# The branch products of the second phase, each computed in two halves of 256 tokens in one bank

**Profiler page.** The page is one execution under the profiler, slowest core; times in us unless marked ns, Lnnn a source line. Parts: engine busy times, 40 slices in busy tenths (PEclk is TensorE's granted clock), DMA queues, the critical chain, the costliest instruction groups (busy, mean ns, idle before and its releaser), DMA issues.

```text
span 1498.1 us, 21379 instructions
## 1 busy us (share of the span) xinstructions
PE 1456.9 (97%) x8368; PEld 1176.9 (79%) x8368; DVE 873.4 (58%) x1442; ACT 520.6 (35%) x893; POOL 125.5 (8%) x118
## 2 busy tenths in 40 slices
PE   5899999999999999999999999999999999999999
PEld 4677887878878788787788778888888888888887
DVE  6888888888888888888887872121212122122211
ACT  3344445454454444445444341211112121211211
POOL 6641000000000000000001930000000000000000
PEclk9999999999999999999999999999999999999999
DMA  7331102012020111201101310101010110101000
GB/s 232 86 106 36 64 22 71 23 42 69 23 71 21 43 52 41 71 22 43 50 8 57 105 35 29 51 6 56 0 56 14 42 41 15 56 0 56 14 14 28
DMA packets 38078, 70.14 MB, mean 47 GB/s; under 512 B 4224, under 2 KB 4224, under 8 KB 38016
## 3 DMA queue, kind: packets, MB, share of 16 engines
q1 hardware_dynamic: 38016, 69.22, 14.4%
HBM read 51.38 MB, written 17.83 MB: 46 GB/s over the span
## 4 chain that ended last, share of the span: by engine, by line
PE 86%; DVE 9%; ACT 3%; issue 1%; DMA 1%; DVEq 0%; SPq 0%; ACTq 0%
PE pair L329 28%; PE pair L330 28%; PE pair L331 28%; DVE gsum L716 2%; DVE gsum L713 2%; PE pair L371 1%; DVE gsum L719 1%; PE pair L343 1%; DVE gsum L709 1%; DVE probs_t L664 1%; ACT g_hi L507 1%; ACT expo L529 1%; ACT expo L527 1%; DVE row_sum L641 1%; DMA k_sb<-k_dram 1%
## 5 line engine op out<-in xcount | busy, mean ns | idle before, releaser
L329 PE MATMUL pair<-x_hi,win_hi 128*128 128x512 f32 x1152 | 457.4, 397 | 21.2 <-DVE gsum L719 11.7
L330 PE MATMUL pair<-x_hi,win_lo 128*128 128x512 f32 x1152 | 452.1, 392 | 0.0
L331 PE MATMUL pair<-x_lo,win_hi 128*128 128x512 f32 x1152 | 451.2, 392 | 0.0
L329 PEld LDWEIGHTS pair<-x_hi,win_hi 128*128 128x128 f32 x1152 | 217.8, 189 | 76.7 <-DVE gsum L719 16.3
L331 PEld LDWEIGHTS pair<-x_lo,win_hi 128*128 128x128 f32 x1152 | 217.8, 189 | 47.0
L330 PEld LDWEIGHTS pair<-x_hi,win_lo 128*128 128x128 f32 x1152 | 217.9, 189 | 44.9
L329 PE MATMUL pair<-g_hi,wout_hi 128*128 128x512 f32 x576 | 227.3, 395 | 2.2 <-DVE g_lo L676 2.2
L507 ACT CAST g_hi<-gsum 128x512 fp32r<-128x512 f32 x144 | 89.3, 620 | 401.1 <-DVE gsum L719 379.4
L331 PE MATMUL pair<-g_lo,wout_hi 128*128 128x512 f32 x576 | 227.1, 394 | 0.0
L330 PE MATMUL pair<-g_hi,wout_lo 128*128 128x512 f32 x576 | 227.0, 394 | 0.0
L765 DVE TENSOR_TENSOR branch_max<-pair,first_branch 128x512 f32<-128x512 f32 x54 | 37.4, 692 | 298.3 <-PE pair L331 280.5
(11 more groups left out here) (73 smaller groups left out, 1342.6 us busy)
## 6 DMA issues: line engine op xcount, KB each, us to landing
q_sb<-q_dram SPq DMA_DIRECT2D x36, 256.0 KB, 3.3
k_sb<-k_dram SPq DMA_DIRECT2D x36, 256.0 KB, 3.8
v_sb<-v_dram SPq DMA_DIRECT2D x36, 256.0 KB, 2.9
out_dram<-stage SPq DMA_DIRECT2D x36, 256.0 KB, 2.0
y_scratch<-stage SPq DMA_DIRECT2D x32, 256.0 KB, 2.1
y_raw<-y_scratch SPq DMA_DIRECT2D x32, 256.0 KB, 3.3
raw<-w_out_dram SPq DMA_DIRECT2D x22, 256.0 KB, 2.9
raw<-w_max_dram SPq DMA_DIRECT2D x18, 256.0 KB, 2.6
```

The lines of the kernel that those rows point to most:

```text
L329: pe.matmul(ps, w_hi, x_hi_, start=start, stop=False)
L330: pe.matmul(ps, w_lo, x_hi_, start=False, stop=False)
L331: return pe.matmul(ps, w_hi, x_lo_, start=False, stop=stop)
```

**Old kernel.**

| what | value |
|---|---|
| median of 3 runs | 1499.1 us |
| the profiled execution: its own time | 1499.88 us |
| the profiled execution: its span in the trace | 1498.1 us |
| TensorE matmul, busy | 1456.9 us, 97% of the span, 8368 matmuls |
| TensorE weight load, busy | 1176.9 us, 79%, 8368 loads |
| VectorE, busy | 873.4 us, 58% |
| ScalarE, busy | 520.6 us, 35% |
| GpSimd, busy | 125.5 us, 8% |
| chain that ended last | TensorE 86%, VectorE 9%, ScalarE 3% |
| mean granted TensorE clock | 0.994 |

**Reference program.**

```python
scores = scale * np.matmul(q_c, k_c.transpose(0, 1, 2, 4, 3))   # chunks of 64 tokens
...                                                             # softmax
out = np.matmul(attn, v_c)                                      # x: 4608 x 512

h = x @ w_in                                                    # 512 -> 2048
g = np.maximum(h, 0.0) + np.log1p(np.exp(-np.abs(h)))
y = g @ w_out                                                   # 2048 -> 512

h = np.maximum(np.maximum(y @ w1, y @ w2), y @ w3)              # 512 -> 768, three times
out = h @ w_out                                                 # 768 -> 512
```

**Change tried.** In `max_tile` each branch product is computed for tokens 0 to 255 and then for tokens 256 to 511. Each half runs through all four `kt`, with the same weights, into its half of the same bank. A new helper issues the three matmuls of a half. The start flag is set on the first matmul of the first half alone, the waits on `y_split` stand in the first half alone, and `branch_ready` is still raised once for a branch, behind the last matmul of the second half. The branch matmuls go from 36 of 512 columns to 72 of 256 for each `m` (3 branches x 4 `kt` x 3 for each half), over all tiles from 1944 to 3888. The output products are as before.

```diff
+            def half_product(ps, w_hi, w_lo, x_hi_, x_lo_, start, stop):
+                pe.matmul(ps, w_hi, x_hi_, start=start, stop=False, skip_group_check=True)
+                pe.matmul(ps, w_lo, x_hi_, start=False, stop=False, skip_group_check=True)
+                return pe.matmul(ps, w_hi, x_lo_, start=False, stop=stop, skip_group_check=True)
+
...
-                        for kt in range(KT):
-                            if m == 0 and j == 0:
-                                pe.wait_ge(y_split, KT * t + kt + 1)
-                            w = slice(P * kt, P * kt + P)
-                            mm = product(max_ps[m % 2][j], wm_hi[u][:, w], wm_lo[u][:, w],
-                                         x_hi[:, kt], x_lo[:, kt], kt == 0, kt == KT - 1)
+                        for c in range(2):
+                            half = slice(TOK // 2 * c, TOK // 2 * c + TOK // 2)
+                            for kt in range(KT):
+                                if m == 0 and j == 0 and c == 0:
+                                    pe.wait_ge(y_split, KT * t + kt + 1)
+                                w = slice(P * kt, P * kt + P)
+                                mm = half_product(max_ps[m % 2][j][:, half], wm_hi[u][:, w],
+                                                  wm_lo[u][:, w], x_hi[:, kt, half],
+                                                  x_lo[:, kt, half], kt == 0 and c == 0,
+                                                  kt == KT - 1)
                         mm.then_inc(branch_ready, 1)
```

**Forecast.** TensorE was taken to bound the second phase; 1499 us plus 33 us for 1944 added matmuls at 17 ns and 1 us at the first tile made 1533, called 1535 us, range 1500 to 1615.

**Outcome.** Run time went up by 1.6%.

The changed kernel takes 1521.16 us (median of 4 runs, 1520.32 to 1521.67) against 1497.9 us of the kernel before (4 runs): the ratio is 1.0159, with a 95% interval from 1.0143 to 1.0175, 23.3 us more. The profiled execution has a span of 1518.5 us.

What follows compares the result with a forecast made beforehand.

Steps and rivals of the forecast that it cites:

- TensorE bounds the phase, so what is added there is added to the time: Second phase: TensorE busy 200.00 us of 200, so whatever the change adds on it reaches the end nearly whole.
- The extra belongs to the matmul and not to its columns: Branch products: time left over beyond 213 ns of columns is a cost of the instruction; halves start every 124 ns.
- The rival that two halves take what one whole took: Branch products: the 17 ns go with the columns, so the kernel stays at about 1500 us; chance 0.10.
- 17 ns for each matmul: Second-phase branch products: 230 ns between starts less 213 ns of columns, paid for 1944 more matmuls, 33 us.
- The load hides behind 107 ns: Branch halves: the weight load must fit behind 107 ns of columns; its 190 ns record is partly latency.
- The other branch of the forecast: Branch halves: the load's own pace is 160 ns, 90 ns more for each of 1944, 175 us: 1675 us; chance 0.18.
- The first tile, 1.4 us: First tile of the phase: after the last split half a product and four halves remain, not one product; 1.4 us more.

**Why the prediction was right.**

The kernel became slower by 1.6%, 1521.16 us against 1497.9 us. The forecast was 1535 us with a range from 1500 to 1615, a rise of 36 us where 23.3 us were measured. The mechanism was right for 16 of the 18 branch blocks of a tile, and its size was too large; that it held at all hangs on where this kernel's operands lie, which the forecast did not consider.

**The main cause.** With whole products of 512 columns matmuls start 226.7 ns apart in 16 of the 18 branch blocks, which is 213.3 ns of columns at 2.4 GHz and 13.3 ns more. Halves start 120.0 ns apart, 106.7 + 13.3. The same 13.3 ns are paid twice: 240.0 against 226.7 ns for each of 9 x 192 whole matmuls, 23 us. TensorE was busy 200.00 of 200 us before and after, so this reaches the end: a tile grew from 65.83 to 68.30 us.

**TensorE bounds the phase, so what is added there is added to the time.** Right: a tile grew by 2.47 us and nine of them account for 22.2 of the 23.3 us.

**The extra belongs to the matmul and not to its columns.** Right as far as whole, half and uneven pieces go, with weights and columns alike modulo 256 bytes as in those 16 blocks: 512, 320 and 256 columns all pay 13.3 ns over their columns. The rival that two halves take what one whole took (no change, chance 0.10) is false for 16 blocks. In the last two blocks, whose weights lie in another tensor, it is true: 2 x 113.3 ns against 228.8 ns. Here the forecast had luck. With the weights laid at other offsets from the columns, two halves cost only 1.5 to 6.6 ns more than one whole; at 96 bytes apart that would be, as an estimate, 1728 x 1.5 = 2.6 us in these blocks, and the rival would have been nearer than the forecast.

**17 ns for each matmul.** This is the term that was mis-sized. It was read from the first seven gaps right behind the output products, 230 ns on average. The first six are uneven, 226 to 236 ns, and only then do they settle at 226.7; over the 192 matmuls from 1034.02 to 1077.56 us the kernel before has 226.8 ns. The term is 13.3 ns in 16 blocks and about nothing in two; 1944 x 17 ns = 33 us should have been 1728 x 13.3 = 23 us.

**The load hides behind 107 ns.** It nearly does. With four pieces of 128 columns matmuls could not start closer than 111.7 ns, and with half as many weight columns the same pieces started 60.0 ns apart; so 111.7 ns goes with the 128 weight columns, and the runs fit it as the pace of a float32r weight load. The halves sit 8 ns above that floor. The other branch of the forecast, a pace of 160 ns read from the float32 transposes (1675 us, chance 0.18), was not the load's own pace. "TensorE: Matmul & The Clock Gate" of the Trainium skill gives the weight load as its columns over 1.2, in its section on LDWEIGHTS, which makes 106.7 ns for 128 as an estimate; the measured pace is 5 ns above. The same page's section on the back-to-back issue gap gives an isolated matmul, without a load budget, its columns over 2.4 and 2.5 ns at full clock. By that the change would cost, as an estimate, 1944 x 2.5 = 5 us; the trace has 13.3 ns over the columns, and the measurement decides.

**The first tile, 1.4 us.** It was forecast that fewer matmuls stand between the waits for the four splits of the moving operand. The mechanism was right, the size 0.6 us: TensorE waited for the third and fourth split in the first half. With the two halves of each matmul side by side, so that a whole product stands between two waits, those 0.6 us were gone and 120.0 ns stayed.

**What the extra is.** It is shown that it depends on where weights and moving columns lie in the partition: with 64 bytes of padding ahead of the phase tensors the output products, untouched by the change, went from 233.3 to 226.7 ns, and with the weights moved by 64 bytes halves went from 120.0 to 117.8 ns, the kernel (with its output products) from 1521.16 to 1510.04 us. With the halves of one matmul side by side 120.0 ns stayed, so neither the order of the halves nor adding to the same bank columns again and again is the cause. Nor is it work of the other engines in the partition: past the first 30 gaps of a tile every gap in the 16 blocks is 119 to 121 ns, while VectorE works for 9 us of 40 there and ScalarE for 5.4, so their work comes and goes and leaves no mark in the gaps. The cause below the place stays open: with weights 64 columns wide the halves lost 6.7 ns, but wholes gained 3.3, and three kernels in which the last two blocks' weights lie the same 29376 bytes behind the columns had 113.3, 117.8 and 117.8 ns. That the reads of weights and of columns get in each other's way is only argued. "SBUF — State Buffer" of the Trainium skill gives TensorE independent read ports for the two, under who interferes with whom; no run here separates a port from the memory behind it.

The better kernel is the one before with the 64 bytes of padding: 1490.54 us against 1498.46, ratio 0.9955 (0.9940 to 0.9971).

**What to carry to other kernels.**

Where TensorE is full, a split of the moving columns can cost the time over the columns once more for each new matmul: 13.3 ns where weights and columns lie alike modulo 256 bytes, 1.5 to 6.6 ns at the other places tried. Read it over a long stretch, not over a few starts behind another kind of product. There is a floor besides, 111.7 ns for a 128 x 128 float32r weight block, so pieces of under about 236 columns (an estimate: 98.4 ns, which with 13.3 make 111.7) cost more still (quarters: 1926.67 us). If a group of matmuls has a longer gap than its neighbours of the same size, try the places of its operands: 64 bytes of padding were worth 8 us here.

**What the runs showed of the hardware.**

- Gaps at a granted clock of 1.00, float32r, 128 x 128 weights loaded for each matmul, weights and columns alike modulo 256 bytes: 226.7 ns (512 columns), 146.7 (320), 120.0 (256); 111.7 for 192 and 128.
- With the place wholes range from 226.7 to 233.6 ns and halves from 113.3 to 120.1 ns; the best place for wholes (alike modulo 256) is one of the two worst for halves (120.0 ns). The distance of weights and columns doesn't settle it alone: at the same 29376 bytes halves had 113.3 ns in one kernel and 117.8 in two others.
- A second matmul with the same weights as the one before loads them again (335 load records beside 336 matmuls) and saves nothing (120.0 ns).
- Narrower weights made matmuls of 512 columns slower, 230.0 ns against 226.7, and those of 256 faster, 113.3 against 120.0.
- The floor of 111.7 ns holds over a stretch, not for each gap: behind a piece of 320 columns the first one of 192 was followed after 89 ns.
